# Two heads' attention outputs turned in one product, and queries and keys transposed together in fp32

### What does this kernel compute?

```python
batch, n_heads, seq, head_dim = (2, 8, 768, 64)
n_clusters = 16
...
q_assign = np.argmax(np.einsum('bhsd,hcd->bhsc', q_n, c_n), axis=-1)
k_assign = np.argmax(np.einsum('bhsd,hcd->bhsc', k_n, c_n), axis=-1)
mask = q_assign[:, :, :, None] == k_assign[:, :, None, :]
scores = scale * np.matmul(q, k.transpose(0, 1, 3, 2))
scores = np.where(mask, scores, -1000000000.0)
scores = scores - np.max(scores, axis=-1, keepdims=True)
attn = np.exp(scores)
attn = attn / (np.sum(attn, axis=-1, keepdims=True) + 1e-09)
return np.matmul(attn, v).astype(np.float32)
...
x = np.ascontiguousarray(attn_out.transpose(0, 2, 1, 3)).reshape(B * S, H * D)
logits = x @ w_gate
```

### What does the change do?

- q and k of a head are loaded side by side into one tile (q in columns 0 to 63, k in 64 to 127 of each row) and transposed as fp32: 6 transposes for 12. ScalarE copies them out in two instructions (for four), with the scale as a value per partition; GpSimd makes the high and low part of the transposed tile instead of the rows, and six DMAs (for four) lay out the operands of the scores.
- The clusters are taken from the fp32 transposes: 6 fp32 products of 32 columns for 12 fp32r ones; VectorE's addition of their high and low results goes.
- A head's output is no longer turned alone. For heads 0 to 6, a DMA brings its far half beside the near one (64 partitions, 96 KB), GpSimd adds the two into one half of oT_pair, and when both batches' outputs are there, one fp32 product per 128 rows with 144 columns turns both. VectorE writes both in one instruction. Head 7 is done as before.
- The opening: all q and k of the first two heads are transposed before anything else, with other counts of filling products; values are split later; half of the first cluster marks' copies go to VectorE.

```diff
+        def tr_columns(c):
+
+            return slice(4 * P * c, 4 * P * c + TR_TILES[c] * P)
...
+            def load_head(at):
+
+                if not live(at):
+                    return
+                n, h, b = at
+                sp.wait_ge(v_split, n - 1)
+                for j in (1, 0):
+                    sp.dma_start(raw_qk[b][:, :, j, :], q_in[j][b, h]).then_inc(qk_in[b], 16)
+                sp.dma_start(raw_v[b][:], q_in[2][b, h]).then_inc(v_in[b], 16)
+
+            def parts(at):
+
+                if not live(at):
+                    return
+                n, h, b = at
+                sp.wait_ge(qk_split, 2 * n + 2)
+                hi, lo = qkT_hi[b], qkT_lo[b]
                 for a in range(2):
                     sp.dma_start(khhT[b][a * D:(a + 1) * D, :].bitcast(F32),
-                                 kT[b][0:D, :].bitcast(F32)).then_inc(parts_in[b], 16)
-                sp.dma_start(kcT[b][0:D, :].bitcast(F32), kT[b][D:P, :].bitcast(F32)).then_inc(parts_in[b], 16)
-
-            def query_part(h, b):
-
-                sp.wait_ge(tr_copied, 4 * (2 * h + b) + 4)
-                sp.dma_start(qcT[b][0:D, :].bitcast(F32), qT[b][0:D, :].bitcast(F32)).then_inc(parts_in[b], 16)
-
-            for a in range(2):
-                sp.dma_start(eye_gate[a * D:(a + 1) * D, :, D:XC],
+                                 hi[D:P, :].bitcast(F32)).then_inc(parts_in[b], 16)
+                for dst, src in ((qcT[b][0:D, :], hi[0:D, :]), (kcT[b][0:D, :], lo[D:P, :]),
+                                 (qT[b][0:D, :], hi[0:D, :]), (qT[b][D:P, :], lo[0:D, :])):
+                    sp.dma_start(dst.bitcast(F32), src.bitcast(F32)).then_inc(parts_in[b], 16)
+
+            def far_half(at, u):
+
+                if not live(at) or is_last(at):
+                    return
+                n, h, b = at
+                sp.wait_ge(oT_done, 2 * n + u + 1)
+                near_, far = slice(b * D, (b + 1) * D), slice((1 - b) * D, (2 - b) * D)
+                sp.dma_start(oT_far[u][near_, :], oT[u][far, :]).then_inc(far_in[u], 16)
+
+            def turn(h, b):
+
+                now, later, after = near(h, b, 0), near(h, b, 2), near(h, b + 1, 2)
+                far_half(now, 0)
+                parts(later)
+                load_head(after)
+                far_half(now, 1)
...
+            def low_piece(at, c):
+
+                n, h, b = at
+                cs = tr_columns(c)
+                at_least(pool, parts_in[b], 96 * h)
+                g.tensor_tensor(qkT_lo[b][:, cs], qkT[b][:, cs], qkT_hi[b][:, cs].bitcast(F32),
+                                ALU.subtract).then_inc(qk_split, 1)
+
+            def split_piece(at, c):
+
+                n, h, b = at
+                cs = tr_columns(c)
+                tiles = [P, TR_TILES[c], P]
+                pool.wait_ge(tr_copied, 2 * n + c + 1)
+                at_least(pool, parts_in[b], 96 * h)
+                g.tensor_tensor(qkT_hi[b][:, cs].rearrange("p (a m) -> p a m", m=P),
+                                qkT[b][:, cs].rearrange("p (a m) -> p a m", m=P),
+                                spread(ones_t[:, 0:TR_TILES[c]], 2, tiles), ALU.mult).then_inc(pool_hi, 1)
+                pool.wait_ge(pool_hi, 2 * n + c - 1)
+                low_piece(at, c)
...
+            def halves_sum(at, u):
+
+                if not live(at) or is_last(at):
+                    return
+                n, h, b = at
+                rows_b = slice(b * D, (b + 1) * D)
+                if u == 0:
+                    pool.wait_ge(qk_split, 2 * n + 6)
+                else:
+                    pool.wait_ge(v_split, n + 3)
+                pool.wait_ge(far_in[u], 16 * (n + 1))
+                at_least(pool, bt_full, 2 * h + u - 1)
+                g.tensor_tensor(oT_pair[u][rows_b, :], oT[u][rows_b, :], oT_far[u][rows_b, :],
+                                ALU.add).then_inc(o_summed, 1)
+                pool.wait_ge(o_summed, 2 * n + u + 1)
+
+            def turn(h, b):
+
+                now, later = near(h, b, 0), near(h, b, 2)
+                ahead = live(later) and not is_second(later[0])
+                if ahead:
+                    split_piece(later, 0)
+                    split_piece(later, 1)
+                halves_sum(now, 0)
+                if ahead:
+                    split_values(later)
+                halves_sum(now, 1)
...
             def copy_tr(at, c):
                 if not live(at):
                     return
                 n, h, b = at
-                src = tr_bank(n, c)
-                act.wait_ge(tr_full, 3 * n + c + 1)
+                act.wait_ge(tr_full, 2 * n + c + 1)
                 if c == 0:
-                    at_least(act, s_full, TPB * (n - 1))
-                    s.copy(kqT[b][:, 0:4 * P], src).then_inc(tr_copied, 1)
-                elif c == 1:
-                    s.copy(kqT[b][:, 4 * P:6 * P], src[:, 0:2 * P]).then_inc(tr_copied, 1)
-                    s.mul(kqT[b][:, 6 * P:8 * P], src[:, 2 * P:4 * P], SCALE).then_inc(tr_copied, 1)
-                else:
-                    s.mul(kqT[b][:, 8 * P:12 * P], src, SCALE).then_inc(tr_copied, 1)
+                    at_least(act, cl_full, n - 1)
+                    at_least(act, qk_split, 2 * n - 2)
+                s.activation(qkT[b][:, tr_columns(c)], tr_bank(n, c)[:, 0:TR_TILES[c] * P], ACT.Identity,
+                             scale=qk_scale[:]).then_inc(tr_copied, 1)
+
+            def first_high(c):
+
+                s.activation(qkT_hi[0][:, tr_columns(c)], tr_bank(0, c)[:, 0:TR_TILES[c] * P], ACT.Identity,
+                             scale=qk_scale[:]).then_inc(first_hi, 1)
...
+            def pair_out(at, u):
+                if not live(at) or is_last(at) or at[2] == 0:
                     return
                 n, h, b = at
                 dve.wait_ge(x_step, 2 * n + 2)
-                dve.wait_ge(bt_full, 2 * n + u + 1)
+                dve.wait_ge(bt_full, 2 * h + u + 1)
+                us = slice(u * HALF, (u + 1) * HALF)
+                v_.tensor_tensor(X[:].rearrange("p (b t) x -> p t b x", b=B)[:, us, :, bass.ds(h * XC, XC)],
+                                 ps_m[:, 0:HALF * B * XC].rearrange("p (j b c) -> p j b c", b=B, c=XC),
+                                 spread(rden[:, :, us].rearrange("p b j -> p j b"), 3, [P, HALF, B, XC]),
+                                 ALU.mult).then_inc(x_done, 1)
...
-                    cluster_sums(later)
                     own_cluster(later)
+                pair_out(now, 0)
...
-                if is_second(n):
-                    pe.wait_ge(second_split, 1 if c == 0 else 2)
-                elif c == 0:
-                    pe.wait_ge(rows_split, 3 * n + 1)
-                    at_least(pe, x_done, 2 * n - 4)
-                    if isinstance(n, int):
+                if c == 0:
+                    pe.wait_ge(qk_in[b], 32 * (h + 1))
+                    if not is_second(n):
                         at_least(pe, own_copied, 4 * n)
-                elif c == 1:
-                    pe.wait_ge(rows_split, 3 * n + 2)
-                    pe.wait_ge(tr_copied, 4 * n + 1)
-                else:
-                    pe.wait_ge(tr_copied, 4 * n + 3)
-                    at_least(pe, x_done, 2 * n - 3)
-                for j in range(4):
-                    t = 4 * c + j
-                    mm = t_.transpose(tr_bank(n, c)[:, j * P:(j + 1) * P].bitcast(F32R),
-                                      (k_rows, q_rows)[t // TPB][b][:, t % TPB].rearrange("p a d -> p (a d)"),
-                                      ident_r[:])
+                        at_least(pe, x_done, 2 * (h - 1))
+                elif not isinstance(n, int) or n > 1:
+                    pe.wait_ge(tr_copied, 2 * n + 1)
+                for j in range(TR_TILES[c]):
+                    mm = t_.transpose(tr_bank(n, c)[:, j * P:(j + 1) * P], raw_qk[b][:, 4 * c + j].rearrange("p a d -> p (a d)"), ident[:])
                 mm.then_inc(tr_full, 1)
 
             def clusters(at):
                 if not live(at):
                     return
                 n, h, b = at
-                pe.wait_ge(tr_copied, 4 * n + 4)
+                pe.wait_ge(tr_copied, 2 * n + 2)
                 c2 = 2 * C
-                cT = cenT[:].rearrange("p h a c -> p (h a c)")[:, bass.ds(h * c2, c2)]
-                for j in range(2 * TPB):
-                    src = (qT if j < TPB else kT)[b]
-                    mm = t_.matmul(cl_bank(n)[:, j * c2:(j + 1) * c2], src[:, (j % TPB) * P:(j % TPB + 1) * P], cT,
+                cT = cen_qk[:].rearrange("p h a c -> p (h a c)")[:, bass.ds(h * c2, c2)]
+                for j in range(TPB):
+                    mm = t_.matmul(cl_bank(n)[:, j * c2:(j + 1) * c2], qkT[b][:, j * P:(j + 1) * P], cT,
                                    start=True, stop=True)
                 mm.then_inc(cl_full, 1)
 
...
+            def pair_turned(at, u):
+                if not live(at) or is_last(at) or at[2] == 0:
+                    return
```

(150 more changed lines are left out.)

180 lines of the change are left out of this document (74 added, 106 removed).

### Where does the old version spend its time?

One profiled execution on the slowest core, in us unless ns is written; L12 is line 12 of the kernel. 1 busy time (PEld: TensorE's weight loads), 2 busy tenths in 40 slices (PEclk: granted clock), 3 DMA queues, 4 the chain that ended last, 5 costly groups with the idle time before them and its releaser, 6 DMA issues.

```text
span 1015.5 us, 18284 instructions
## 1 busy us (share of the span) xinstructions
PE 996.8 (98%) x6650; PEld 919.2 (91%) x6650; DVE 609.6 (60%) x1355; ACT 444.7 (44%) x862; POOL 425.0 (42%) x349
## 2 busy tenths in 40 slices
PE   8999999999999999999999999999999999999996
PEld 7889999999988999999999888999889998889995
DVE  6788888888867455556045445554486554455542
ACT  6888888888831111113242322332343323223320
POOL 4424232323101111112456757656567755566542
PEclk9999999999999999999999999999999999999999
DMA  5232323232155555557722122122112321221201
GB/s 139 77 84 81 78 79 84 72 83 69 31 126 185 180 182 182 182 182 223 242 66 84 42 84 83 46 81 81 44 63 83 125 83 47 79 83 53 72 1 63
DMA packets 87314, 99.64 MB, mean 98 GB/s; under 512 B 18096, under 2 KB 57040, under 8 KB 87248
## 3 DMA queue, kind: packets, MB, share of 16 engines
q1 hardware_dynamic: 84960, 92.38, 30.1%
q0 software_dynamic: 2288, 6.36, 1.9%
HBM read 79.81 MB, written 6.32 MB: 85 GB/s over the span
## 4 chain that ended last, share of the span: by engine, by line
PE 94%; DVE 2%; ACT 2%; POOL 1%; issue 1%; DVEq 0%; POOLq 0%
PE ps_y L1569 10%; PE ps_y L1570 10%; PE ps_y L1568 10%; PE ps_h L1595 8%; PE ps_y L1610 8%; PE ps_h L1570 7%; PE ps_h L1568 7%; PE ps_h L1569 7%; PE ps_t L1449 6%; PE ps_s L1436 4%; PE ps_o L1463 3%; PE ps_o L1464 3%; PE ps_s L1437 3%; PE ps_m L1483 2%; PE ps_m L1410 2%; PE ps_m L1396 1%
## 5 line engine op out<-in xcount | busy, mean ns | idle before, releaser
L624 POOL TENSOR_TENSOR w_lo<-w_sum,w_hi 128x1792 fp32r<-128x1792 f32 x32 | 129.8, 4078 | 62.4 <-ACT w_hi L830 62.4
L1570 PE MATMUL ps_y<-b_lo,h_hi 128*128 128x512 f32 x384 | 149.8, 390 | 0.0
L1569 PE MATMUL ps_y<-b_hi,h_lo 128*128 128x512 f32 x384 | 149.8, 390 | 0.0
L1568 PE MATMUL ps_y<-b_hi,h_hi 128*128 128x512 f32 x384 | 149.5, 389 | 0.0
L1358 DVE SCALAR_TENSOR_TENSOR Y<-ps_y,ids_all,Y 128x512 f32<-128x512 f32 x84 | 63.0, 750 | 134.9 <-PE ps_y L1570 134.9
L1568 PE MATMUL ps_h<-x_hi,w_hi 128*128 128x384 f32 x384 | 128.7, 335 | 0.0
L1570 PE MATMUL ps_h<-x_lo,w_hi 128*128 128x384 f32 x384 | 128.6, 335 | 0.0
L1569 PE MATMUL ps_h<-x_hi,w_lo 128*128 128x384 f32 x384 | 128.5, 335 | 0.0
L630 POOL TENSOR_TENSOR b_lo<-b_raw,b_hi 128x2048 fp32r<-128x2048 f32 x16 | 74.0, 4626 | 115.8 <-ACT b_hi L837 115.0
L1009 DVE TENSOR_TENSOR p_lo<-ps_t,p_hi 128x384 fp32r<-128x384 f32 x192 | 99.8, 547 | 27.3 <-ACT p_hi L750 25.8
L1000 DVE TENSOR_REDUCE neg_max<-ps_s 128x1 f32<-128x768 f32 x96 | 91.2, 950 | 13.2 <-PE ps_s L1437 12.7
(11 more groups left out here) (241 smaller groups left out, 2215.9 us busy)
## 6 DMA issues: line engine op xcount, KB each, us to landing
w_sum<-in_moe_w_dram SPq DMA_DIRECT2D x64, 256.0 KB, 3.2
b_raw<-in_moe_w_dram SPq DMA_DIRECT2D x16, 1024.0 KB, 5.2
raw_a<-in_moe_w_dram SPq DMA_DIRECT2D x8, 1024.0 KB
raw_b<-in_moe_w_dram SPq DMA_DIRECT2D x8, 1024.0 KB, 8.4
odd_a<-in_moe_w_dram SPq DMA_DIRECT2D x8, 1024.0 KB
odd_b<-in_moe_w_dram SPq DMA_DIRECT2D x8, 1024.0 KB, 8.0
khhT<-kqT SPq DMA_DIRECT2D x32, 192.0 KB, 3.2
raw_k<-in_k_dram SPq DMA_DIRECT2D x16, 192.0 KB, 2.4
```

What stands on the lines that cost most here:

```text
L624: g.tensor_tensor(w_lo[t][:], w_sum[t][:, 1:8], w_hi[t][:].bitcast(F32), ALU.subtract).then_inc(wlo_done[t], 1)
L1568: t_.matmul(dst, w_hi, x_hi, start=first, stop=False)
L1569: t_.matmul(dst, w_lo, x_hi, start=False, stop=False)
L1570: return t_.matmul(dst, w_hi, x_lo, start=False, stop=last)
```

### What were the times without the change?

| | |
|---|---|
| time, median of 3 runs | 1018.62 us (1018.21 to 1019.12) |
| span of the profiled execution | 1015.5 us |
| first scores product in the chain that ended last | at 16.15 us |
| last turned output (L1483) on TensorE | at 292.94 us |
| one head's turn, from the L1483 product at 220.21 us to the one at 237.29 us | 17.08 us |
| busy over the span: PE / DVE / ACT / POOL | 98% / 60% / 44% / 42% |
| granted TensorE clock, all 40 slices | 9 tenths or more |
| L1595, fp32 products with 192 columns, 256 of them: share of the span in the chain | 8% |
| raw_k<-in_k_dram, 192 KB, issue to landing | 2.4 us |
| khhT<-kqT, 192 KB, issue to landing | 3.2 us |

### What was predicted before the run?

TensorE, busy all 17.10 us of a turn, was taken as the bound: about 16 us saved over some 14 turns, plus 1 from the opening, less some 5 of stalls and 1 to 2 of small waits: 1007.5 us, range 1001.5 to 1014.5.

### What happened to the run time?

Run time went up by 1.9%.

| | before | after |
|---|---|---|
| median | 1018.41 us (1017.65 to 1019.12, 4 runs) | 1038.18 us (1034.51 to 1041.13, 4 runs) |
| span of the profiled execution | 1015.5 us | 1032.7 us |
| last turned output on TensorE | 292.94 us | 310.04 us |

The ratio is 1.0194, 95% interval 1.0181 to 1.0207: the change made the kernel 1.9% slower. The profiled execution was the fastest of its four, so it shows the lower end of the loss. All of it lies in the attention: the last turned output came 17.1 us later, and the span grew by 17.2 us.

A forecast was written before the change was run, and what follows sets the result against it.

The forecast's parts named there:

- TensorE's saved work: Attention, TensorE: transposes save 0.35 us, cluster products 0.1 at most, turning 0.7; together 1.15 us a turn, about 16 us.
- That the turn would shrink to 15.9 us: Attention turns: TensorE sets the pace at 17.10 us; ScalarE and VectorE lose work too and stay below the new 15.9.
- The hop of the second far half: Pair's second output: copy, DMA and GpSimd's addition take 4.2 to 5.5 us; TensorE stalls 0.5 to 1 us every second turn.
- the strongest way to the other side: Far halves' DMAs queue behind loads and layout DMAs; TensorE stalls 2 to 3 us a pair; 1021 us; slower: 0.09.
- The opening: Start of the kernel, before the attention's steady turns: gains about 1 us.
- Nothing behind the attention changes: Part of the kernel after the attention: its time stays as before.

### Why was the prediction wrong?

The forecast was 1007.5 us, 11 us faster; the kernel became 19.8 us slower. Here a turn is one head's share of the attention, a pair is the two batches' outputs of one head, and the far half is the half of an output that a DMA must bring to the other 64 partitions before GpSimd can add it. The main cause of the slowdown is that the second far half of each pair reached TensorE too late: TensorE waited 11.2 us for it in all, and then lost clock. With that DMA issued ahead of the next loads, one line moved, the kernel took 1020.9 us instead of 1038.2. But even there it was not faster than before: the step that failed first is that the turns would shrink with TensorE's work.

- **TensorE's saved work** was put at 1.15 us a turn. This was right or too low. Six fp32 transposes took 0.50 us a turn against 1.05 for the twelve fp32r ones; the cluster products 1.26 against 1.25 to 1.35; a pair's turning 0.64 + 0.84 us every second turn, against 1.4 to 1.5 in every turn.
- **That the turn would shrink to 15.9 us, because ScalarE and VectorE are busy for less**, is the step that failed first. Without any wait for the pair's sum the turns took 16.5 and 17.5 us, 17.0 in the mean, against 17.15 before. Over 14 turns that is some 15 of the 31 us between forecast and measurement (an estimate). A busy time per turn was not a bound here, because each engine's work waits for another's: transpose, exponential or high part on ScalarE, low part or maximum on VectorE, next transpose. With outputs turned one by one a turn, with its two turning products, took 16.70 us; with pairs, a turn with none took 16.5. So leaving them out of one turn gained 0.2 us, and putting the pair's two into the other cost 1.0. One single product had stood directly ahead of the fourth score tile. With it gone, TensorE waited there 0.5 us for an exponential in every turn (7.3 us in 15 waits); with outputs turned one by one that wait was 0.4 us once. Two trials show that the chain holds the turn. A new order took that wait away and left the turns no shorter, and starting two groups of transposes a microsecond later cost 9.7 us.
- **The hop of the second far half** was put at 4.2 to 5.5 us in a budget of 4.1, a stall of 0.5 to 1 us a pair. The budget was right, and the strongest way to the other side named this cause. What was mis-sized is the DMA, put at 2.4 us "or more": it took 3.4 to 3.7 us to land, on DMA engines 9 tenths busy with the loads and layout DMAs issued ahead of it. In the first pair SyncE also issued it 2.7 us after the copy was ready, in the others 0.2 to 0.5. The stall was 1.6 to 1.7 us in five pairs and 3.0 in the first, 11.2 us over six. With q and k loaded in whole rows instead of pieces of 256 bytes (which leaves out their interleaving, so that the outputs are not the reference's) it was 7.3 us and the kernel took 1029.6 us; with the far half first it landed in 2.0 to 2.5 us and there was no stall.
- **The clock** was left out, and it is some 6 of the 19.8 us. After three of the six waits TensorE's granted clock fell (to 0.83 over ten microseconds in two of them), and the six turning passes behind took 1.6 us instead of 0.84. With the wait filled by useless small products the kernel took 1032.1 us: 6.0 us back, though nothing came earlier. The Trainium skill, page "TensorE: Matmul & The Clock Gate", section "Part 1: The HAM clock gate (the "warmup" mystery)", tells of the two levels, 1.2 and 2.4 GHz, set by how busy the array has been lately. The trace agrees in part: in the turns it was below 1.00 only behind such waits, but of five waits of 1.6 to 1.7 us three left it at 1.00.
- **The opening** was to gain 1 us. The first scores came at 18.51 us instead of 16.15, with TensorE waiting 1.3 us for the cluster marks and 0.92 us for the last of six layout DMAs. The next two heads made it up; the third turn's clusters began at 56.12 against 56.42 us. No gain of its own is seen.
- **"Nothing behind the attention changes"** held: 17.1 us of the 17.2 us in span were lost before the last turned output.

In numbers, twelve turns (56 us on) took 206.9 us before and 223.6 after. With the far half first they took 208.8; there VectorE's eight small instructions on the domain probabilities collided with GpSimd's work. With these instructions moved as well the turns took 204.1, and the kernel before with only this move took 206.1. So hop, clock and that collision cost 19.5 us, and everything else gained 2.0. With outputs turned one by one and the same move they took 200.3: the pairs lost 3.8 us to the old way even where nobody waited for them. The good half of the change is the fp32 transpose of q and k. With the opening and without the pairs it took 1015.8 us, and 1011.9 (ratio 0.994, 0.992 to 0.996) once GpSimd kept out of VectorE's way at one place.

Left open: the first pair's turn was the longest, 24.7 us. Its trace accounts for it (the late issue, the wait of 3.0 us, the clock of 0.84 over 66 to 88 us), but none of these was changed by itself. What decides whether the clock falls behind a wait is open too: waits of 1.64 and 1.68 us were followed by a fall, waits of 1.59, 1.61 and 1.69 us were not.

### What carries over to other kernels?

Before work is taken off the busiest engine, ask what it fills: in this chain of engines with 2 to 3 us of slack each, two products in gaps cost 0.2 us a turn and two others elsewhere a full microsecond. A new hop by DMA must be priced as it lands beside the transfers that are in flight ahead of it (here 3.6 us instead of 2.1), and with its place in the issuing queue; a stall of TensorE must be priced with what its clock may lose afterwards. When one wait is removed, look again at which engines now work at the same time.

### What did the runs show of the hardware?

- While GpSimd worked on SBUF tiles, three VectorE instructions of 48 columns took 1.0, 1.3 and 0.6 us instead of 0.2. Each ended as one of GpSimd's did: in the kernel with outputs one by one GpSimd's instructions ran 68.23 to 69.27, 69.35 to 70.61 and 70.57 to 71.18 us, and VectorE's ended at 69.33, 70.66 and 71.25. With GpSimd held back they were short again, and the kernel took 1011.9 us instead of 1015.8. The Trainium skill, page "SBUF — State Buffer", section "SBUF: two separate sides", says that GpSimd and some VectorE instructions (two inputs from SBUF, or a fast mode) share one port pair, held for a whole instruction; the trace agrees, since the low parts of the probabilities, which have one input in PSUM, took 0.98 to 1.02 us for two with GpSimd busy or not.
- To issue one DMA kept SyncE's queue for 0.34 to 0.38 us (the loads of q, k and v before), 0.6 to 1.3 us (the same loads after the change) and 0.5 to 0.7 us (the layout DMAs); nine in a row kept it for 6.3 us. Pieces of 256 bytes are not the whole reason: the load of v has whole rows in both kernels and took 0.38 us before and 0.59 after the change.
- A wait of TensorE can cost twice itself. With no wait the pair's long turn took 17.5 us, with a wait of 1.6 to 1.7 us and the clock at 1.00 19.2 to 19.3 us, and with a wait of 1.64 or 1.68 us and the clock's fall 20.8 and 21.0 us.
